# Convolution and two gated layers on one core: the first tiles' casts and order of weights, and the last store

## The diff under test

The second-half pieces of the gate and value weights are rounded before the activations of tiles 3, 4 and 4 (before: 1, 2 and 3), the next outward pieces before tiles 5 and 6 (before: 4 and 6). Their loads are issued ahead of the third block of x. TensorE's taps, the last sum, the rounding and the low part of block 0's convolution go by halves of the batch. GpSimd makes the low parts of the first three pieces. One idle matmul is left out. The last block is stored in two DMAs, the second on ScalarE's queue.

```diff
--- before.py
+++ after.py
@@ -35,7 +35,7 @@
     TAPS = 2 * K
     PE_TAPS = 5
     FIRST_TILES = 3
-    IDLE = (5, 1)
+    IDLE = 5
     EARLY = 1
     G = B + B // 2
     assert D == 3 * R and N == 512 and B == 4 and T1 % 4 == 0 and T2 % RING == 0
...
@@ -244,8 +249,10 @@
         def low_of(n):
 
 
+            if n < 3:
+                return first_w_lo, split_upto[2]
             if n < PIECES1:
-                return w1_lo, split_upto[max(n, 2)]
+                return w1_lo, split_upto[n] - split_upto[2]
             return w2_lo, split_upto[n] - split_upto[PIECES1 - 1]
 
         def staged(n, a, b):
@@ -263,6 +270,10 @@
         def turned_half(bank):
             return hp[:, bank, 0:B * R].rearrange("p (b d) -> p b d", b=B)
 
+        def part_of(half):
+
+            return hp[:, 2 - 2 * half, 0:N // 2].rearrange("p (b s) -> p b s", s=P)
+
         def gate_of(j, t):
 
 
@@ -273,6 +284,10 @@
 
         HALVES = (slice(0, N // 2), slice(N // 2, N))
 
+        def two(half):
+
+            return slice(half * (B // 2), (half + 1) * (B // 2))
+
         def turned_main(half):
 
             banks = hp[:, 2:4, :] if half == 0 else acc[:, 1:4:2, :]
@@ -291,7 +306,7 @@
         def x1_home(j):
             return xs0 if isinstance(j, int) and j == NB - 1 else xs1
 
-        FIRST_AT = {1: [4], 2: [5], 3: [6], 4: [7], 6: [8]}
+        FIRST_AT = {3: [4], 4: [5, 6], 5: [7], 6: [8]}
         SECOND_AT0 = {T1 - 5 + n: [PIECES1 + n] for n in range(5)}
         SECOND_AT1 = {n: [PIECES1 + 5 + n] for n in range(len(pieces) - PIECES1 - 5)}
 
@@ -326,9 +341,11 @@
             def swap_first():
 
                 xs = x0_home(0).bitcast(F32)
+                sp.wait_ge(half_hi, 1)
                 sp.wait_ge(x0_hi, 2)
                 sp.dma_start(xs[lower, 2, :], xs[upper, 0, :]).then_inc(high_swapped, 16)
                 sp.dma_start(xs[upper, 2, :], xs[lower, 0, :]).then_inc(high_swapped, 16)
+                sp.wait_ge(half_lo, 1)
                 sp.wait_ge(x0_lo, 2)
                 sp.dma_start(xs[lower, 3, :], xs[upper, 1, :]).then_inc(x0_swapped, 16)
                 sp.dma_start(xs[upper, 3, :], xs[lower, 1, :]).then_inc(x0_swapped, 16)
@@ -362,14 +379,9 @@
                 sp.dma_start(out_v[bass.ds(j * P, P), :, :], o_sb).then_inc(o_room, 16)
 
             def store_last(j):
-                to = out_v[j * P:(j + 1) * P, :, :]
-                sp.wait_ge(o_last, 1)
-                sp.dma_start(to[:, :, P:D], o_sb[:, :, P:D]).then_inc(o_room, 16)
-                for half in range(2):
-                    b = slice(half * (B // 2), (half + 1) * (B // 2))
-                    sp.wait_ge(turn_copied, half + 2)
-                    sp.wait_ge(o_last, half + 2)
-                    sp.dma_start(to[:, b, 0:P], o_sb[:, b, 0:P]).then_inc(o_room, 16)
+                sp.wait_ge(o_last, 2)
+                sp.wait_ge(turn_copied, 2)
+                sp.dma_start(out_v[j * P:(j + 1) * P, two(0), :], o_sb[:, two(0), :]).then_inc(o_room, 16)
 
             sp.sem_inc(o_room, 16)
             load_x(0)
@@ -379,8 +391,10 @@
             load_piece(FIRST - 1)
             spread_x0(0)
             swap_first()
+            for n in range(FIRST, SECOND_HALF + 1):
+                load_piece(n)
             load_x(2)
-            for n in range(FIRST, PIECES1 + 6):
+            for n in range(SECOND_HALF + 1, PIECES1 + 6):
                 load_piece(n)
             swap_x0(1)
             spread_x0(1)
...
@@ -445,6 +459,12 @@
                     pool.wait_ge(w_hi, split_upto[n] - len(pieces[n][2]) + k + 1)
                     nc.gpsimd.tensor_tensor(l, staged(n, a, b), h.bitcast(F32), ALU.subtract).then_inc(w2_lo, 1)
 
+            def first_lo(n, part):
+
+                a, b, h, l = pieces[n][2][part]
+                pool.wait_ge(w_hi, 3 * part + n + 1)
+                nc.gpsimd.tensor_tensor(l, staged(n, a, b), h.bitcast(F32), ALU.subtract).then_inc(first_w_lo, 1)
+
             def add_y1_rest(j):
                 pool.wait_ge(y1_crossed, 16 * (j + 1))
                 nc.gpsimd.tensor_tensor(y1_parts[lower, :], y1_parts[lower, :], moved[lower, :], ALU.add) \
@@ -461,6 +481,9 @@
                 nc.gpsimd.tensor_tensor(z_parts[lower, :], z_parts[lower, :], moved[lower, :], ALU.add) \
                     .then_inc(z_rest_done, 1)
 
+            for part in range(2):
+                for n in range(3):
+                    first_lo(n, part)
             for n in range(PIECES1, len(pieces)):
                 piece_lo(n)
             add_y1_rest(0)
@@ -493,11 +516,12 @@
 
             def first_tiles():
 
+                pe.wait_ge(half_lo, 1)
                 pe.wait_ge(x0_lo, 2)
                 for part in range(3):
                     if part:
                         pe.wait_ge(*((high_swapped, 32) if FIRST_SLICES[part] == 1 else (x0_spread, 64)))
-                    pe.wait_ge(w1_lo, part + 1)
+                    pe.wait_ge(first_w_lo, part + 1)
                     for t in range(FIRST_TILES):
                         low, up = into(gate_of(0, t), w1, x0_home(0), columns(t), FIRST_SLICES, part)
                         if part == 2:
@@ -628,13 +652,14 @@
 
             def first_taps():
 
-                pe.wait_ge(xT_copied, 2)
                 pe.wait_ge(halo_ready, 1)
-                for k in range(PE_TAPS):
-                    pe.wait_ge(tap_square, k + 1)
-                    mm = pe.matmul(hp[:, 2, :].rearrange("p (b s) -> p b s", b=B), diagonals[:, k, :], xT[:, 0:B, k:k + P],
-                                   start=k == 0, stop=k == PE_TAPS - 1)
-                mm.then_inc(conv_part, 1)
+                for half, copied in enumerate(((half_copied, 1), (xT_copied, 2))):
+                    pe.wait_ge(*copied)
+                    for k in range(PE_TAPS):
+                        pe.wait_ge(tap_square, k + 1)
+                        mm = pe.matmul(part_of(half), diagonals[:, k, :], xT[:, two(half), k:k + P],
+                                       start=k == 0, stop=k == PE_TAPS - 1)
+                    mm.then_inc(conv_part, 1)
 
             def trailing(prev):
 
@@ -673,10 +698,9 @@
                             out2(j, t, prev)
 
             pe.wait_ge(zeroed, 1)
-            idle(IDLE[0])
+            idle(IDLE)
             pe.wait_ge(heads, 8)
             turn_rest(0)
-            idle(IDLE[1])
             pe.wait_ge(soft, 8)
             for tile in range(2):
                 pe.matmul(hp[:, tile, 0:K], head_of[:, tile, :], soft_w[:], start=True, stop=True) \
@@ -771,6 +795,16 @@
                 act.copy(xT[:, g0:g1, HALO:HALO + P], acc[:, 2 * j + 1 - n, 0:(g1 - g0) * P].rearrange(
                     "p (g s) -> p g s", s=P)).then_inc(xT_copied, 1)
 
+            def first_x_copy(half):
+
+                b = two(half)
+                return act.copy(xT[:, b, HALO:HALO + P], acc[:, 0, HALVES[half]].rearrange("p (b s) -> p b s", s=P))
+
+            def first_high(half):
+                act.wait_ge(first_summed, half + 1)
+                act.copy(x0_home(0)[:, 0, HALVES[half]].rearrange("p (b s) -> p b s", s=P), y0[:, two(half), :]) \
+                   .then_inc(x0_hi if half else half_hi, 1)
+
             def diagonal(k):
                 act.activation(diagonals[:, k, :], ident[:], ACT.Copy, scale=taps[:, 0, k:k + 1]).then_inc(tap_square, 1)
 
...
@@ -879,21 +913,24 @@
             act.wait_ge(heads, 8)
             act.wait_ge(soft, 9)
             diagonal(0)
-            xT_copy(0, 1)
-            for k in range(1, PE_TAPS):
+            act.wait_ge(x_turned, 2)
+            first_x_copy(0).then_inc(half_copied, 1)
+            diagonal(1)
+            first_x_copy(1).then_inc(xT_copied, 1)
+            for k in range(2, PE_TAPS):
                 diagonal(k)
             first_hi(0, 0)
             act.wait_ge(conv_step, K)
             x0_rest_high()
             first_hi(1, 0)
-            act.wait_ge(conv_step, TAPS)
-            x0_high(0)
+            for half in range(2):
+                first_high(half)
             first_hi(2, 0)
+            for n in range(3):
+                first_hi(n, 1)
             act.wait_ge(halo_ready, 2)
             for n in range(2):
                 xT_copy(1, n)
-            for n in range(3):
-                first_hi(n, 1)
             for n in range(3, FIRST):
                 piece_hi(n)
             gated(0, None, pieces_at={**FIRST_AT, **SECOND_AT0})
@@ -908,6 +945,9 @@
             last_of((2, NB - 1))
             z_copy(NB - 1)
             turn_copy_last(NB - 1)
+            act.wait_ge(o_last, 3)
+            act.wait_ge(turn_copied, 3)
+            act.dma_start(out_v[(NB - 1) * P:NB * P, two(1), :], o_sb[:, two(1), :]).then_inc(o_room, 16)
 
         @block.vector
         def _(dve):
@@ -943,16 +983,10 @@
                 dve.tensor_tensor(lo[:, t % RING, :], hid_t[:, t % 4, :], hi[:, t % RING, :].bitcast(F32),
                                   ALU.subtract).then_inc(done, 1)
 
-            def first_lo(n, part):
-
```

(43 more changed lines are left out.)

## The program it belongs to

```python
# x (4, 4096, 192), weight (8, 7): causal convolution of 7 taps, softmax over the taps, 8 groups of channels
w = softmax(weight, axis=-1)                       # per group of 24 channels
y0[b, s, c] = sum_k w[c // 24, k] * x_padded[b, s + k, c]
y0 = y0.reshape(16384, 192)
# first layer, w_gate and w_val (192, 1536), w_out (1536, 192)
y1 = (sigmoid(y0 @ w_gate) * (y0 @ w_val)) @ w_out
# second layer, w_in (192, 2048), w_out (2048, 192)
out = (relu(y1 @ w_in) ** 2) @ w_out2
```

## Where the time went without the edit

| what | value |
|---|---|
| time, median of 3 | 2347.14 us (2346.88 to 2349.18) |
| profiled execution | 2347.37 us, span 2345.6 us |
| TensorE busy | 2335.0 us (100%) |
| VectorE busy | 1883.7 us (80%) |
| ScalarE busy | 1277.0 us (54%) |
| GpSimd busy | 149.6 us (6%) |
| TensorE's waits | 3.2 us for VectorE's `lo`, 1.5 for the first zeros, 1.3 for `xs`, 0.7 for `xT`, 0.3 for `z` |
| spreading DMAs `xs<-y_rest` of block 0 | land 2.5 to 3.0 us after issue |
| GpSimd subtraction, 128x512 | 1.29 us, two beside VectorE's work 3.52 us |

### Its profile

The page is one execution under the profiler, slowest core; times in us unless marked ns, Lnnn a source line. Parts: engine busy times, 40 slices in busy tenths (PEclk is TensorE's granted clock), DMA queues, the critical chain, the costliest instruction groups (busy, mean ns, idle before and its releaser), DMA issues.

```text
span 2345.6 us, 54325 instructions
## 1 busy us (share of the span) xinstructions
PE 2335.0 (100%) x20528; PEld 1926.1 (82%) x20528; DVE 1883.7 (80%) x3970; ACT 1277.0 (54%) x2348; POOL 149.6 (6%) x121
## 2 busy tenths in 40 slices
PE   8999999999999999999999999999999999999999
PEld 6888888888888888888888888888888888888887
DVE  7778788788788787887878878788787787887856
ACT  5545555455555455545555545555555554555556
POOL 1200000000000000000000000000000000000000
PEclk9999999999999999999999999999999999999999
DMA  6111111111110111111111111111111111111101
GB/s 165 43 32 41 35 47 42 31 47 29 47 49 25 47 29 49 47 25 47 33 45 47 29 45 40 36 47 42 32 47 29 47 45 29 47 29 49 41 19 37
DMA packets 93871, 99.28 MB, mean 42 GB/s; under 512 B 8784, under 2 KB 77904, under 8 KB 93840
## 3 DMA queue, kind: packets, MB, share of 16 engines
q1 hardware_dynamic: 93584, 98.27, 16.9%
q10 hardware_dynamic: 256, 0.59, 0.1%
HBM read 19.27 MB, written 12.58 MB: 14 GB/s over the span
## 4 chain that ended last, share of the span: by engine, by line
PE 99%; DVE 0%; DMA 0%; ACT 0%; issue 0%; SPq 0%; DVEq 0%; ACTq 0%
PE hp L490 55%; PE acc L539 26%; PE acc L547 17%; PE hp L491 1%; PE acc L540 0%; PE acc L548 0%; PE hp L635 0%; DMA stage<-in_moe_w_val_dram 0%; PE hp L610 0%; DVE w L950 0%; ACT xT L771 0%; PE hp L682 0%; ACT w L707 0%; DVE y L999 0%; DVE xs L956 0%
## 5 line engine op out<-in xcount | busy, mean ns | idle before, releaser
L490 PE MATMUL hp<-xs,w 64*128 64x512 f32 x5751 | 1396.6, 386 | 1.4 <-DVE xs L956 1.3
L491 PE MATMUL hp<-xs,w 64*128 64x512 f32 x5751 | 1396.5, 386 | 0.0
L490 PEld LDWEIGHTS hp<-xs,w 64*128 64x128 f32 x5751 | 1058.6, 184 | 228.6 <-DVE xs L956 1.6
L491 PEld LDWEIGHTS hp<-xs,w 64*128 64x128 f32 x5751 | 1058.6, 184 | 0.0
L943 DVE TENSOR_TENSOR lo<-hid_t,hi 128x512 fp32r<-128x512 f32 x896 | 613.4, 688 | 63.9 <-ACT hi L731 59.7
L761 ACT ACTIVATE act_t<-hp 128x512 f32<-128x512 f32 x383 | 229.5, 599 | 692.8 <-PE hp L490 689.0
L539 PE MATMUL acc<-hi,wo 64*128 64x512 f32 x1792 | 549.4, 386 | 3.2 <-DVE lo L943 3.2
L540 PE MATMUL acc<-hi,wo 64*128 64x512 f32 x1792 | 549.4, 386 | 0.0
L764 ACT ACTIVATE act_t<-hp 128x512 f32<-128x512 f32 x512 | 302.6, 598 | 186.1 <-PE hp L491 186.1
L539 PEld LDWEIGHTS acc<-hi,wo 64*128 64x128 f32 x1792 | 329.7, 184 | 74.0 <-issue 3.6
L929 DVE TENSOR_TENSOR hid_t<-hp,act_t 128x512 f32<-128x512 f32 x383 | 264.2, 690 | 156.1 <-ACT act_t L761 147.6
(11 more groups left out here) (105 smaller groups left out, 2157.2 us busy)
## 6 DMA issues: line engine op xcount, KB each, us to landing
xs<-xs SPq DMA_DIRECT2D x158, 256.0 KB, 3.8
xs<-y_rest SPq DMA_DIRECT2D x128, 128.0 KB, 3.0
out_dram<-stage SPq DMA_DIRECT2D x31, 384.0 KB, 2.6
xin<-in_x_dram SPq DMA_DIRECT2D x30, 384.0 KB, 3.3
moved<-y_parts SPq DMA_DIRECT2D x32, 128.0 KB, 2.2
moved<-z_parts SPq DMA_DIRECT2D x31, 128.0 KB, 2.2
stage<-in_moe_w_out_dram SPq DMA_DIRECT2D x7, 384.0 KB, 5.2
stage<-in_moe_w_in_dram SPq DMA_DIRECT2D x12, 128.0 KB, 2.8
```

The source lines that it names most:

```text
L490: low = pe.matmul(banks[:, 0, :], w[lower, wk, c], xs[lower, xk, :], start=s, stop=e)
L491: up = pe.matmul(banks[:, 1, :], w[upper, wk, c], xs[upper, xk, :], start=s, stop=e)
```

## Timing with the edit

About level: a run takes 0.18% less time than it did.

| | before | after |
|---|---|---|
| median of 22 runs each | 2347.22 us (2346.23 to 2351.3) | 2344.59 us (2342.7 to 2346.3) |
| mean of the same runs | 2348.32 us | 2344.46 us |
| ratio, 95% interval | | 0.9982 (0.9976 to 0.9988) |
| profiled execution | 2347.37 us, span 2345.6 | 2345.07 us, span 2343.2 |
| TensorE busy | 2335.0 us | 2335.1 us |

The change makes the kernel 0.18% faster, 2.8 to 5.6 us by the interval. The two profiled executions are 2.4 us of span apart, nearly all of it decided in the first 62 us: from the first sum of `y1` on, every such sum in 32 blocks comes 2.38 to 2.39 us earlier. The runs of one kernel spread over 4 to 5 us, those before in two groups: 13 of the 22 took 2346.2 to 2347.5 us and nine 2349.1 to 2351.3.

A forecast was written before the change was run, and what follows sets the result against it. TensorE, busy 2335.0 of 2345.6 us, sets the time, so only the two ends can gain: 4.9 + 0.5 (start) + 0.5 (store) - 0.6 (VectorE) = 5.3 us, or 2341.8 us, range 2340.3 to 2344.3.

The forecast's parts named there:

- the main step: After tile 3 of the gate: rounding the fifth piece two tiles later removes TensorE's pause and slow clock, 4.9 us.
- the start: Opening: halves, without a weight subtraction between, start TensorE about 1.1 us earlier; after a wait for spreading transfers, 0.5 kept.
- the store: At the end: two stores on two queues instead of three following each other on one should bring 0.5 us.
- The wait for the spreading transfers near 15 us: Second slice of the first tiles would wait 0.3 to 0.8 us, as the four transfers are issued as before.
- VectorE's load: Tiles 5 to 8: casts of three pieces within two tiles may make them wait a few tenths; 0.6 us taken off.
- The opposite case of the prediction: GpSimd's six subtractions delay later pieces 2 to 3 us, ScalarE stalls at tile 4: about 2349.5 us; slower 0.04.

## Afterwards

### Why the prediction was right in direction and too large in size

Predicted were 2341.8 us, 5.3 us less than before, with a range from 2340.3 to 2344.3. Measured was a ratio of 0.9982, which is 4.2 us less and puts the kernel at 2343.0 us, inside the range; the median itself, 2344.59 us, stands 0.3 us above it. The prediction had the main step right. That the total came so near is partly luck: of its four terms two were missed (the start and the store), one that mattered was absent (block 1), and in the two profiled executions the steps add up to 2.4 us. The rest of the 4.2 lies in the spread of the runs, which the prediction did not have.

- **The main cause: a rounding ahead of an activation.** Before, ScalarE had to round the fifth piece of weights ahead of tile 1's activation and waited 3.19 us for its transfer; TensorE then paused 3.23 us at the first outward product, and the granted clock behind it was 0.66 over five microseconds, with 3.4 us at 1.2 GHz. The prediction gave 4.9 us for removing both by rounding the piece two tiles later. Measured, the kernel after went from 0.60 us behind to 4.55 us ahead across this stretch: 5.15 us. With the new table alone, the time from the first tile to the first sum of `y1` in block 1 fell from 50.00 to 46.71 us; with the whole change it fell to 46.97. With only the order of the loads changed it was 49.54, with a pause of 2.67 us and a clock dip left, and no gain (ratio 1.0001). So the order on ScalarE made the pause, and the table is what removed it.
- **The start, predicted 0.5 us earlier, was 0.65 us later in the profile.** The reason given, that rounding and subtracting by halves shortens the chain, held: 1.46 us from the end of TensorE's taps to the first tile against 2.15, 0.7 saved. What was missed is the clock: TensorE's taps took 5.67 us against 4.57. The trace's record of the upper clock starts at 9.50 us after and at 5.52 before, ahead of the taps, and steps of one matmul shape stand 0.85 us apart ahead of such a record and 0.43 behind it. This moment moves without any change to the opening too: with only the table of roundings changed it was 13.20 us, and the first tile came at 17.06. Where it was 10.86 us in two kernels, the one with halves started its first tile at 14.96 us and the one with whole tiles at 15.90, 0.94 earlier. So with the clock rising at one moment the start was gained, and the 0.65 us lost go with the moments of the two profiled executions, which is luck and no step of the change.
- **GpSimd beside VectorE, not priced at the start.** GpSimd's two subtractions stretched a multiplication of VectorE from 0.48 to 1.23 us and a subtraction from 0.42 to 1.22. VectorE's own taps so ended at 12.20 us in place of 11.02, and the spreading transfers began at 11.56 and not, as assumed, at 10.39. With the low parts back on VectorE both operations were at 0.48 and 0.42 again. In the profile this did not set the first tile, since TensorE's taps ended later still, at 12.92; where the clock rises as early as 5.52 us it may, which no profile here shows. The wait for the spreading transfers near 15 us, for which the prediction had taken 0.6 us off the start, did not come.
- **VectorE's load, priced at 0.6 us, cost 0.9.** The lead fell from 4.55 to 3.63 us between the second outward product and tile 10. VectorE is busy with hardly a gap from 20 to 45 us. About half of the loss came at one point, at tile 9 (40.80 us), where TensorE's step was 0.70 us in place of 0.23: just ahead, beside a second-layer subtraction of GpSimd, two taps of VectorE took 2.18 us in place of 1.14. With the table alone the same pause is there (0.72 us at 43.48), so it comes with the earlier tiles and not with GpSimd's first low parts.
- **The step that was missing: a part of the lead was given back at block 1.** TensorE stood 1.1 us at its first tile, till the last spreading transfer of block 1 landed, issued at 48.1 and 4.6 us under way. Before, TensorE came there at 55.23 us and found them ready. The lead fell from 3.62 to 2.38 us. VectorE makes those inputs and had gained less than TensorE: its last low part of block 1's convolution began 2.73 us earlier, at 44.21 against 46.94. With block 1's convolution one tile earlier that low part began at 41.77, but SyncE's queue handed the spreads over at 45.80 as late as ever, because second-layer pieces stood in front; they landed after 4.0 us at most, the wait fell to 0.15 us, and the time from the first tile to that sum from 46.97 to 46.22 us. Some 0.4 us of this is scatter: with nothing changed but the idle matmuls at the start left out, it was 46.53. That the inputs were late is shown; whether VectorE or the transfers' own time weighs more isn't.
- **The store, predicted to bring 0.5 us, brought 0.04.** Its last transfer was handed over 0.6 us earlier measured from the last sum (3.10 against 3.73 us), but took 2.4 us to land where the former last ones took 1.9 to 2.0.
- **The sum** of the profile: +5.15 - 0.60 - 0.92 - 1.25 + 0.04 = 2.42 us, the 2.4 us between the spans. The median over 22 runs moved by 2.6, the mean by 3.9: the profiled execution of before belongs to the quicker group of its runs (13 of 22 at 2346.2 to 2347.5 us, nine at 2349.1 to 2351.3), with its taps at the upper clock throughout. An estimate for an equal, late clock, with +0.94 for the start in place of -0.60, is 4.0 us.
- **What stays open.** How much of the spread, 2346.2 to 2351.3 before and 2342.7 to 2346.3 after, the clock in the taps explains: a first tile 3.33 us later with nothing changed ahead of it shows the size, and 2347.4 with 3.3 more is 2350.7, where the slower runs of before lie; but only one execution of each kernel was profiled. What sets the moment at which the clock rises stays open. The one idle matmul that was left out wasn't tried alone. Without all six (five fewer than in the kernel after) the clock rose at 10.57 us, earlier than in four of the seven kernels that have them, and the median was 0.4 us higher, with overlapping intervals.

The opposite case of the prediction, late pieces that bring the pause back at tile 4, did not come: GpSimd's four later subtractions took 4.39 us and the pieces were issued 1.15 us later than before, but ScalarE waited for no piece longer than 0.68 us.

### What to carry to other kernels

When an in-order engine has a job that waits for a transfer ahead of a job that feeds the bottleneck, move the first one behind; this costs one line and was worth more than everything else here. Then follow the lead to the next place where a side engine's output is due: an engine that had slack while the bottleneck paused (VectorE, for block 1's inputs) has none afterwards, and the queue that carries its output may be the next limit right behind it. Before moving work to GpSimd, look at what VectorE does at the same time, and before the lengths of two openings are compared, compare the step between equal matmuls in them: a difference there is the clock's and not the change's.

### What the runs showed of the hardware

- In the opening the step of one 512-column matmul was 0.85 us until about 13 us in one execution and 0.43 us from 7 us on in another, with the same instructions ahead; the first tile moved from 13.73 to 17.06 us. The first record of the upper clock starts at 13.20 us in the one and at 5.52 in the other, and between 9.49 and 12.26 in the six others. The windows' granted clock reads 1.00 from the start in all of them, as time without a record counts as full. The Trainium skill, "TensorE: Matmul & The Clock Gate", part "The HAM clock gate", says that the point where the clock rises isn't tied to the kernel's start, and warns that the clock's trace events can't be fully trusted. The eight traces agree with the first. On the second, each record that starts within the taps starts where the step halves.
- Leaving out five idle matmuls, TensorE's first work otherwise, raised the median by 0.4 us, with overlapping intervals, and the upper clock came at 10.57 us.
- VectorE beside GpSimd: 0.48 to 1.23 us for a multiplication by a per-partition factor of 128x512, 0.42 to 1.22 for a subtraction of 128x256, both from SBUF. The half sum with one input in PSUM took 0.42 us after, when GpSimd stood idle. The Trainium skill, "GPSIMD Engine Reference", section "Specifications", has GpSimd's SBUF interfaces shared with VectorE, in contention with its two-port modes and with two SBUF inputs. The subtraction, with two inputs in SBUF, fits; whether the multiplication ran in such a mode no row here shows.
